# Dispatch of gathered tiles: the turns of tiles 3 to 11 move from the first layer of an expert's tile into and behind its second layer

### What does this kernel compute?

```python
mask = q_bucket[:, :, :, None] == k_bucket[:, :, None, :]
scores = np.where(mask, scale * np.matmul(q, k.transpose(0, 1, 3, 2)), -1000000000.0)
...
e_idx = np.argmax(logits, axis=1)
gate_w = probs[np.arange(N), e_idx]
for e in range(E):                       # N, D, E, F = 1536, 512, 8, 1024
    mask = e_idx == e
    h = np.maximum(x[mask] @ w1[e], 0.0)
    out[mask] = gate_w[mask, None] * (h @ w2[e])
...
h = x @ w_in                             # 512 -> 2048
g = np.maximum(h, 0.0) + np.log1p(np.exp(-np.abs(h)))
return (g @ w_out).astype(np.float32)
```

### What was edited?

TensorE runs the eight blocks of tile 1's first layer in one run, with only `turn_y(0)` in the middle. The turn of tile 3 stands behind it, those of tiles 4 to 8 among the second layer's products, and those of 9 to 11 at their end. ScalarE and VectorE take their steps in an order that goes with it: activations and splits of tile 1 and the input of tile 2 come ahead of most gathered tiles, and the w1 split of expert 0 is cut in two. Register arithmetic on tile counts takes its maximum with 1 by an instruction.

```diff
--- before.py
+++ after.py
@@ -316,7 +316,7 @@
             n_regs, count_regs = read_table(engine, 2)
             taken = engine.alloc_register("taken")
             engine.reg_load(taken, table0[0:1, 1:2])
-            base, upto, first = (engine.alloc_register(name) for name in ("base", "upto", "first"))
+            base, upto, first, more = (engine.alloc_register(name) for name in ("base", "upto", "first", "more"))
             engine.reg_alu(base, engine.snap(taken, min_val=0, max_val=P), 0, ALU.add)
             engine.reg_mov(first, 1)
             for e in range(E):
@@ -326,7 +326,8 @@
                        engine.snap(upto, min_val=0, max_val=B * S),
                        engine.snap(first, min_val=e + 2 if e else 1, max_val=MAX_TILES - 1))
                 engine.reg_mov(base, upto)
-                engine.reg_alu(first, first, engine.snap(n_regs[e], min_val=1, max_val=TILES), ALU.add)
+                engine.reg_alu(more, n_regs[e], 1, ALU.max)
+                engine.reg_alu(first, first, more, ALU.add)
             yield None, None, None, engine.snap(first, min_val=E + 2, max_val=MAX_TILES)
 
 
@@ -420,11 +421,13 @@
             n_regs, = read_table(sp, 1)
             tiles = sp.alloc_register("tiles")
             sp.reg_mov(tiles, 1)
+            more = sp.alloc_register("more")
             for n in range(TILES):
                 sp.wait_ge(gathered[n], 16)
             for e in range(1, E):
                 if e >= RING:
-                    sp.reg_alu(tiles, tiles, sp.snap(n_regs[e - RING], min_val=1, max_val=TILES), ALU.add)
+                    sp.reg_alu(more, n_regs[e - RING], 1, ALU.max)
+                    sp.reg_alu(tiles, tiles, more, ALU.add)
                 before_e = sp.snap(tiles, min_val=e, max_val=MAX_TILES - 1) if e >= RING else 1
                 sp.wait_ge(hB_done, before_e)
                 load_w1(e)
@@ -767,7 +770,7 @@
 
             def high_x(g, at):
 
-                act.wait_ge(hB_done, g)
+                act.wait_ge(hB_done, g if type(g) is not int else 1)
                 nc.scalar.activation(xth[:, :, :], xT[:, :, bass.ds(at, P)], ACT.Copy).then_inc(xh_ready, 1)
 
             def take_rows(g, half):
@@ -842,18 +845,17 @@
             act.wait_ge(xT_ready, 2)
             nc.scalar.activation(xTf[:, :, :], xT[:, :, bass.ds(nc.scalar.snap(of_first[1], min_val=0, max_val=P), P)],
                                  ACT.Copy).then_inc(xTf_ready, 1)
-            for n in range(3, 7):
+            for n in range(3, 5):
                 gated(n)
             take_y(0)
-            for n in range(7, TILES - 1):
+            act.wait_ge(xT_ready, TPGR)
+            high_x(2, nc.scalar.snap(nxt, min_val=0, max_val=2 * P))
+            take_h(1, psA[1], hA_done, hB_done, 2)
+            for n in range(5, TILES):
                 gated(n)
-            take_h(1, psA[1], hA_done, hB_done, 2, (0,))
-            gated(TILES - 1)
-            take_h(1, psA[1], hA_done, hB_done, 2, (1,))
             high_x2(0, 0)
             act.wait_ge(xT_ready, TILES)
             act.wait_ge(pad_ready, 1)
-            high_x(2, nc.scalar.snap(nxt, min_val=0, max_val=B * S))
             for e in range(E):
                 n_e, base_e, upto_e, first = next(tiles_of) if e else of_first
                 if e:
@@ -1204,10 +1206,10 @@
                             ALU.add).then_inc(source_ready, 1)
 
 
-            def w1_low(e):
+            def w1_low(e, halves=range(2)):
                 if e == 0:
                     dve.wait_ge(hB_done, 2)
-                for h in range(2):
+                for h in halves:
                     fs = slice(h * F // 2, (h + 1) * F // 2)
                     dve.wait_ge(w1h_ready, 2 * e + h + 1)
                     V.tensor_tensor(w1l[e % RING][:, :, fs], w1s[e % RING][:, :, fs],
@@ -1254,6 +1256,7 @@
                 high, low = (woh_end, wol_end) if type(k) is int and k == STEPS - 1 else (woh[u], wol[u])
                 V.tensor_tensor(low[:, :], rawo[u][:, :], high[:, :].bitcast(F32), ALU.subtract).then_inc(wo_split, 1)
 
+            dve.sem_inc(x2_ready, 1)
             w2_low(0, (0, 1))
             for n in range(3):
                 take_xT(n)
@@ -1264,21 +1267,21 @@
             dve.reg_mov(col, of_first[1])
             dve.reg_alu(nxt, of_first[1], P, ALU.add)
             dve.reg_alu(nxt, nxt, of_first[2], ALU.min)
+            w2_low(0, (2, 3))
+            low_h(1, psA[1], (0,))
+            w1_low(0, (0,))
             for n in range(3, 5):
                 take_xT(n)
-            w2_low(0, (2,))
-            for n in range(5, 7):
+            low_h(1, psA[1], (1,))
+            for n in range(5, 9):
                 take_xT(n)
-            w2_low(0, (3,))
-            for n in range(7, TILES):
+            low_x(2, nc.vector.snap(nxt, min_val=0, max_val=2 * P))
+            for n in range(9, TILES):
                 take_xT(n)
-            dve.sem_inc(x2_ready, 1)
-            low_h(1, psA[1])
+            w1_low(0, (1,))
             low_x2(0, 0)
             dve.wait_ge(xT_ready, TILES)
             dve.wait_ge(pad_ready, 1)
-            low_x(2, nc.vector.snap(nxt, min_val=0, max_val=B * S))
-            w1_low(0)
             for e in range(E):
                 n_e, base_e, upto_e, first = next(tiles_of) if e else of_first
                 if e:
@@ -1634,6 +1637,27 @@
                         last = T.matmul(ps7[:, :], hTl[:, f, :], w2h[:, f, :], start=False, stop=(f == FC - 1))
                 last.then_inc(y_done, 1)
 
+            def first_tile_second_layer():
+
+                for half, high, low in ((0, hAh_ready, hA_ready), (1, hBh_ready, hB_ready)):
+                    fs = range(half * FC // 2, (half + 1) * FC // 2)
+                    pe.wait_ge(high, 1)
+                    for f in fs:
+                        if f % QUART == 0:
+                            pe.wait_ge(w2_split, f // QUART + 1)
+                        T.matmul(ps7[:, :], hTh[:, f, :], w2h[:, f, :], start=(f == 0), stop=False)
+                        T.matmul(ps7[:, :], hTh[:, f, :], w2l[0][:, f, :], start=False, stop=False)
+                        if f % QUART == QUART - 1:
+                            turn_x(TPGR + 1 + half * TPGR + f // QUART % 2)
+                    pe.wait_ge(low, 1)
+                    for f in fs:
+                        last = T.matmul(ps7[:, :], hTl[:, f, :], w2h[:, f, :], start=False, stop=(f == FC - 1))
+                    if half == 0:
+                        turn_x(2 * TPGR)
+                last.then_inc(y_done, 1)
+                for n in range(3 * TPGR, TILES):
+                    turn_x(n)
+
             def turn_y(g):
 
                 pe.wait_ge(y_ready, g + 1)
@@ -1656,10 +1680,10 @@
             pe.wait_ge(xTf_ready, 1)
             for f in range(FC):
                 first_layer((f,), w1s[0], xTf)
-                turn_x(f + 3)
-            turn_x(FC + 3)
-            turn_y(0)
-            w2_products(0, 1)
+                if f == FC // 2 - 1:
+                    turn_y(0)
+            turn_x(TPGR)
+            first_tile_second_layer()
             for e in range(E):
                 n_e, _, _, first = next(tiles_of) if e else of_first
                 with nc.tensor.Fori(0 if e else 1, n_e) as i:
```

### Where does the old version spend its time?

How to read it: one execution, slowest core, us unless ns; L and a number is a source line. 1 busy time by engine, 2 the same in 40 slices (tenths; PEclk the granted TensorE clock), 3 DMA queues, 4 the chain that set the end, 5 groups by cost and what they waited for, 6 DMA issues and landing times.

```text
span 722.2 us, 13063 instructions
## 1 busy us (share of the span) xinstructions
PE 706.3 (98%) x4028; PEld 602.1 (83%) x4028; DVE 557.7 (77%) x897; ACT 488.3 (68%) x920; POOL 326.9 (45%) x300
## 2 busy tenths in 40 slices
PE   7999999999999989999999999999999999999996
PEld 4999999999998678888888888788887888878884
DVE  8999999999997576359981353698788788887874
ACT  7888888888887547379972554765666665666563
POOL 7987897797732600000000000355455755457543
PEclk9999999999999999999999999999999999999998
DMA  4215411132063576059980000232332432234221
GB/s 137 73 41 175 165 40 59 48 134 64 18 235 116 147 256 234 27 199 349 340 335 0 0 0 7 81 117 87 103 102 87 149 113 87 89 99 162 87 78 67
DMA packets 40530, 85.05 MB, mean 118 GB/s; under 512 B 5584, under 2 KB 9840, under 8 KB 40496
## 3 DMA queue, kind: packets, MB, share of 16 engines
q1 hardware_dynamic: 37776, 77.01, 31.9%
q0 software_dynamic: 2000, 6.98, 3.0%
q10 hardware_dynamic: 720, 0.64, 0.3%
HBM read 76.82 MB, written 6.68 MB: 116 GB/s over the span
## 4 chain that ended last, share of the span: by engine, by line
PE 92%; DVE 3%; ACT 1%; issue 1%; DMA 1%; POOL 1%; another core or an unknown queue 1%; ACTq 0%; SPq 0%; DVEq 0%
PE psA L1694 17%; PE psA L1607 11%; PE psA L1414 10%; PE ps L1444 9%; PE psA L1420 8%; PE psA L1718 6%; PE psA L1722 6%; PE psA L1719 6%; PE ps L1628 4%; PE ps L1629 4%; PE ps L1634 4%; PE ps L1455 3%; PE psA L1542 1%; PE ps L1388 1%; PE ps L1420 1%
## 5 line engine op out<-in xcount | busy, mean ns | idle before, releaser
L608 POOL TENSOR_TENSOR hres<-hexp,hres 128x512 f32<-128x512 f32 x46 | 59.9, 1302 | 303.7 <-DVE hres L1342 205.9
L680 ACT ACTIVATE pTh<-psA 128x384 fp32r<-128x384 f32 x192 | 83.8, 490 | 33.3 <-PE psA L1420 32.0
L970 DVE TENSOR_TENSOR pTl<-psA,pTh 128x384 fp32r<-128x384 f32 x192 | 98.0, 552 | 10.4 <-ACT pTh L680 8.7
L963 DVE TENSOR_SCALAR_CACHE_REDUCE psA<-psA 128x768 f32<-128x768 f32 x96 | 91.9, 957 | 1.2 <-PE psA L1414 1.2
L1414 PE MATMUL psA<-K,Q 128*128 128x384 f32 x384 | 89.7, 355 | 1.7 <-ACT probs L664 1.6
L664 ACT ACTIVATE probs<-psA,negmax 128x768 f32<-128x768 f32 x96 | 87.3, 910 | 0.1
L881 ACT ACTIVATE habs<-psA 128x512 f32<-128x512 f32 x48 | 28.7, 598 | 79.0 <-PE psA L1694 79.0
L1249 DVE TENSOR_TENSOR wil<-rawi,wih 128x512 fp32r<-128x512 f32 x48 | 79.7, 1662 | 0.0
L1233 DVE SCALAR_TENSOR_TENSOR hTl<-psA,hTh 128x512 fp32r<-128x512 f32 x32 | 22.0, 689 | 67.8 <-ACT hTh L785 67.8
L611 POOL TENSOR_TENSOR hsum<-hsum,hres 128x512 f32<-128x512 f32 x46 | 69.6, 1513 | 8.2 <-POOL hres L608 8.2
L1718 PE MATMUL psA<-woh,sh 128*128 128x512 f32 x180 | 70.5, 391 | 0.0
(11 more groups left out here) (254 smaller groups left out, 1687.2 us busy)
## 6 DMA issues: line engine op xcount, KB each, us to landing
w2s<-in_moe_w SPq DMA_DIRECT2D x9, 2048.0 KB, 10.3
w1s<-in_moe_w SPq DMA_DIRECT2D x9, 2048.0 KB, 8.9
rawi<-in_moe_w_in SPq DMA_DIRECT2D x48, 256.0 KB, 2.6
rawo<-in_moe_w_out SPq DMA_DIRECT2D x48, 256.0 KB, 2.7
raw<-in_qk SPq DMA_DIRECT2D x16, 384.0 KB, 3.0
vs<-in_v SPq DMA_DIRECT2D x16, 192.0 KB, 2.4
x_rows<-X SPq DMA_DIRECT2D x1, 1728.0 KB, 6.4
x_rows<-X SPq DMA_DIRECT2D x1, 1512.0 KB, 5.7
```

The costliest lines, as they stand in the source:

```text
L680: nc.scalar.activation(pTh[u // TPGR % 2][:, g * TPH:(g + 1) * TPH, u % TPGR * P:(u % TPGR + 1) * P], turn_ps(s)[:, g, 0:HALF].rearrange(" ...
L963: V.tensor_scalar(psA[u % 2][:, :, 0:HALF], psA[u % 2][:, :, 0:HALF], PENALTY, PENALTY, ALU.min, ALU.min, accum_out=negmax[:, u % 4:u % 4 ...
L970: V.tensor_tensor(pTl[u // TPGR % 2][:, g * TPH:(g + 1) * TPH, cols], turn_ps(s)[:, g, 0:HALF].rearrange("p (t n) -> p t n", t=TPH), pTh[u ...
```

### What were the times without the change?

| what | before |
|---|---|
| time, median of 3 | 718.82 us (718.80 to 719.88) |
| span of the profiled execution | 722.2 us |
| TensorE matmul busy | 706.3 us (98%) |
| VectorE, ScalarE, GpSimd busy | 557.7, 488.3, 326.9 us |
| TensorE's share of the chain that ended last | 92% |
| tile 1: first matmul of the first layer | 249.48 us |
| tile 1: first matmul of the second layer | 264.94 us in the chain |
| tile 2: first matmul | 270.46 us in the chain |
| tile 2 from start to start of tile 3 | 270.46 to 282.61 us |

### Faster or slower?

The kernel needs nearly the same time, 0.16% more.

The changed kernel took 720.38 us (median of 21 runs, 720.04 to 721.75), the kernel before 719.13 us (21 runs, 718.80 to 720.12). The ratio is 1.0016 with a 95% interval of 1.0011 to 1.0022: slower by 1.25 us. The two profiled executions say the opposite, a span of 718.3 us against 722.2.

The account below looks back on a forecast made before the run. TensorE's path was taken as the bound: 8.0, 2.6 and 5.5 us give 16.1, with two waits 17.1 against 20.98, so 3.9 us less. Likeliest time 715.0 us, range 713.6 to 717.2.

Parts of the forecast that it names:

- the 20.98 us of the stage before: Old order, tile 1's first matmul to tile 2's start (249.48 to 270.46): 20.98 us, including a 3.78 us wait.
- 17.1 us forecast for the new stage: New order, first matmul to next tile: 16.1 us without a wait, plus waits of about 0.3 and 0.7 us.
- the 3.78 us: First layer of the first regular tile: TensorE held until an unseen transfer lets the next gathered tile be scaled.
- two waits: New stage: about 0.3 us at the turn of tile 5 and about 0.7 us at the last two turns.
- 16.1: New stage without waits: first layer with one turn 8.0 us, nine turns 2.6 us, 24 products 5.5 us.
- the 3.9 us forecast: Saving on TensorE's path in this stage: 17.1 us against 20.98, so 3.9 us less.
- the first wait: Turn of tile 5 waits about 0.3 us, as VectorE copies tile 3 only after the first half w1 split.
- The wait at the last turns: End of the new stage: the last two turns alternate with scaling and copy and wait about 0.7 us.
- the second half of the w1 split: Starts near 267.6 and ends near 269.9 us, about 1 us before its products want it.
- The way to a slower kernel that was named: Each of nine turns waits 1.3 us for scaling and copy, plus one w1 split: about 725.6 us; slower 0.04.

### Why was the prediction wrong?

**The main cause.** In most executions the old order has no long wait to save. The new order adds two waits of about 0.7 us each at TensorE and saves one of about 0.4 us. The order of before, with only the register arithmetic changed, took 719.24 us, and in its trace tile 1 needs 16.60 us from its first matmul to the start of tile 2. The changed kernel needs 17.67 us there, 1.07 more, and its time is 1.25 us longer. The parts behind the stage agree within 0.1 us.

**Failed: the 20.98 us of the stage before.** The forecast took the time from tile 1's first matmul to the start of tile 2 in the old order, with a wait of 3.78 us and a granted clock of 0.75 behind it, from the one profiled execution and subtracted the saving from the median of the others. That execution was not like the others: its span of 722.2 us lies 3 us above the timed median, where the spans of all other runs lie 1.7 to 2.3 us below their times (716.9 to 718.7 us in the old order). Tile 2 starts at 270.46 us in it and at 265.61 in the typical trace, 4.85 us later, which is the whole difference of the two spans (722.2 and 717.3). With the comparison on one basis, 17.1 us forecast for the new stage against 16.60 would already have meant slower by 0.5 us.

**Failed: the reading of the 3.78 us.** The forecast took them for a transfer that lands late and holds back the scaling of a gathered tile. The trace of that execution speaks against it. VectorE's copy of tile 3 needs no gather of its own, only that tile's turn, and it started with the scaling of tile 5, 0.06 us apart, as it does in the typical trace. Both wait for `xT_done`, which TensorE raises at the end of a turn; the chain has ScalarE's wait for it, L764, at 253.72. In the long execution of before:

```profile
250.29 0.54 PE L1420 MATMUL psA<-ident_r,xs_bits 128*128 128x128 f32 x4
...
253.72 0.69 DVE L1225 COPY xT<-psA 128x512 f32<-128x512 f32 x1 [5.04 <-remote]
253.78 0.72 ACT L765 ACTIVATE xs<-xin,gate_at 128x512 f32<-128x512 f32 x1 [3.87 <-remote]
```

In the typical one, the old order with only the register arithmetic changed:

```profile
249.66 0.54 PE L1423 MATMUL psA<-ident_r,xs_bits 128*128 128x128 f32 x4
...
250.24 0.69 DVE L1228 COPY xT<-psA 128x512 f32<-128x512 f32 x1 [2.28 <-PE psA L1423]
250.29 0.72 ACT L768 ACTIVATE xs<-xin,gate_at 128x512 f32<-128x512 f32 x1 [1.58 <-PE psA L1423]
```

From the recorded end of the turn to the copy it took 0.04 us in the typical execution and 2.89 in the long one (250.83 to 253.72). The next turn shows it again: recorded up to 252.08 us, with its copy at 255.94 and the scaling that waits for the same signal at 256.00. So what came late was TensorE's signal that a turn is done: "another core or an unknown queue" was here neither a transfer nor a register load. The ends of matmuls are modelled, and whether TensorE finished late or only its signal did, and why, stays open.

**Right: what the new stage is made of.** The forecast gave 17.1 us with an unbroken first layer and two waits; 17.67 was measured. Without the waits it gave 16.1, and 16.28 was measured with both taken away. Part of that is luck, as two errors cancel (below). The profile's own span fell from 722.2 to 718.3 us, the 3.9 us forecast, but only because that one execution of before was long.

**Undersized: the first wait.** The wait for the copy of tile 3, which stands behind VectorE's w1 split, was put at 0.3 us. With that half split on GpSimd the stage fell by 0.70 us. The wait at the last turns was put at 0.7 us, and that was right: with the turn of tile 9 ahead of the last four products, the stage fell by 0.68 us. Together they took off 1.39 us, and the time was 719.46 us beside 719.13 for before.

**Two errors that cancel: what a turn does to what follows it.** All products were priced at 0.23 us and all blocks of the first layer at 0.96. Behind a turn the first product takes 0.30, and four in a row 1.00, so the 24 products took 6.0 us and not 5.5. The price of a block was that of one behind a turn; unbroken, the first layer with one turn took 7.53 us, and not 8.0. The cost moved with the turns and did not grow.

**Right: the rest.** The first layer ran without a wait, and the second half of the w1 split, from 267.19 to 269.47, ended before its products wanted it at 270.80. The way to a slower kernel that was named, with a full scaling and copy at each of nine turns and 725.6 us, did not happen: TensorE's matmuls stood idle before only two of the nine turns. Its sum of 27.8 us also leaves out the w1 split that its own sentence adds.

**The clock.** The granted clock was 0.75 between 255 and 259 us in the profiled execution of before, and 1.00 from 255 to 260 us in the typical execution and in the changed kernel. The Trainium skill, "TensorE: Matmul & The Clock Gate", section "What's actually happening", says that the array's clock is released by activity and has just two levels. The trace of before agrees: the granted clock is 1.00 from 255 to 257 us and 0.50 from 258 to 260, which are the levels of 2.4 and 1.2 GHz, and 0.75 is the mean of a window that holds both. It fell after TensorE had stood idle for 1.51 us (to 254.56) and 0.73 us (to 256.77). In the typical execution these two gaps are absent and the clock stays at 1.00, so this loss was not there to be saved either.

### What carries over to other kernels?

Compare the profiled execution's own time, or its span, with the timed runs before a wait is priced from it; if the span does not lie where the spans of the other runs lie, find the stretch that makes the difference and do not take it as what a change can save. When work is moved from a stage in which other engines are free into one in which they have duties, list each engine's order there: a 2.3 us operation ahead of a 0.7 us copy in one queue holds up everyone who waits for the copy. When a chain names an unknown queue, see in the code what each engine that was held waits for: two engines released together point at the one semaphore that both want. Two buffers that alternate want something else between the last uses, so turns left at the end of a stage wait for the round trip.

### What did the runs show that was not expected?

- One execution of the same program was about 5 us (0.7%) longer than the others, with TensorE's signals of two turns up to 3.8 us late and the half clock behind the gaps that this made. None of the 59 timed runs of before shown beside the kernels here took over 720.4 us.
- GpSimd did the half split of w1 (128 x 2048) in 4.62 us, where VectorE takes 2.28. VectorE's copies beside it, from PSUM, kept their 0.69 us. The Trainium skill, "GPSIMD Engine Reference", section "Specifications", names VectorE instructions with two SBUF inputs and those in a two-port mode as the ones that contend with GpSimd. The copies are of neither kind as far as their operands show, and the trace agrees. Beside this split VectorE ran no instruction with two SBUF inputs, so the case with contention is not shown here.
- A turn costs 0.07 to 0.09 us beside its own 0.29, in what follows it on TensorE: 0.30 against 0.23 us for one split product, 1.00 against 0.91 for four, 0.96 against 0.89 for a block of the first layer.
